# Score tile ahead of the value products in one step of six, in an attention and MLP kernel

### What is the reference?

```python
q_bits = (np.einsum('bhsd,dk->bhsk', q, proj) > 0)   # k_bits likewise; buckets from the bits
...
mask = q_bucket[:, :, :, None] == k_bucket[:, :, None, :]
scores = scale * np.matmul(q, k.transpose(0, 1, 3, 2))
scores = np.where(mask, scores, -1000000000.0)
scores = scores - np.max(scores, axis=-1, keepdims=True)
attn = np.exp(scores)
attn = attn / (np.sum(attn, axis=-1, keepdims=True) + 1e-09)
return np.matmul(attn, v).astype(np.float32)
```

### What was edited?

In the step kt = LAG = 3 TensorE now computes the score tile first and the value products after it. In the steps kt = 1 and 5 the order stays. No instruction is added or taken away, and no other engine's order changes.

```diff
+                    n = 3 * u + SCORES_AHEAD + kt // 2
+                    scored = kt % 2 == 1 and not (end and n >= 0)
+                    if scored and kt == LAG:
+                        score_tile(p, n)
                     if not (first and m < LAG):
                         values(p, m - LAG)
-                    n = 3 * u + SCORES_AHEAD + kt // 2
-                    if kt % 2 == 1 and not (end and n >= 0):
+                    if scored and kt != LAG:
                         score_tile(p, n)
```

### What did one profiled run look like?

The page is one execution under the profiler, slowest core; times in us unless marked ns, Lnnn a source line. Parts: engine busy times, 40 slices in busy tenths (PEclk is TensorE's granted clock), DMA queues, the critical chain, the costliest instruction groups (busy, mean ns, idle before and its releaser), DMA issues.

```text
span 758.9 us, 12645 instructions
## 1 busy us (share of the span) xinstructions
PE 725.2 (96%) x3996; PEld 645.6 (85%) x3996; DVE 406.8 (54%) x787; ACT 344.7 (45%) x728; POOL 172.5 (23%) x198
## 2 busy tenths in 40 slices
PE   6789999999999989999999999999999999999998
PEld 6578887888788878989888888988899899898997
DVE  2699989898989986556463654422311131113111
ACT  1578788887878787333332445323111111111110
POOL 2243525253353577000000036425000000000000
PEclk9699999999999999999999999999999999999999
DMA  5685665545565410000001024203120020001001
GB/s 125 138 193 136 130 145 122 118 111 118 119 142 121 102 51 1 1 0 1 6 0 60 0 61 135 80 21 100 42 84 0 1 83 0 0 0 42 1 1 41
DMA packets 58352, 49.95 MB, mean 66 GB/s; under 512 B 33872, under 2 KB 48720, under 8 KB 57296
## 3 DMA queue, kind: packets, MB, share of 16 engines
q1 hardware_dynamic: 58320, 49.53, 25.7%
HBM read 23.57 MB, written 3.15 MB: 35 GB/s over the span
## 4 chain that ended last, share of the span: by engine, by line
PE 81%; DVE 10%; issue 5%; ACT 2%; SPq 1%; DMA 1%; DVEq 0%; ACTq 0%
PE psum L597 72%; PE psum L613 8%; DVE chunks L1104 4%; DVE row_min L1130 4%; SPq L326 1%; PE psum L778 1%; DVE exp_args L1137 1%; ACT oT L904 1%; ACT chunks L912 1%; DVE denom L1149 0%; DMA chunks<-bits 0%; DMA proj_in<-in_proj_dram 0%; ACT x L931 0%; DVE res L1343 0%; ACT chunks L904 0%
## 5 line engine op out<-in xcount | busy, mean ns | idle before, releaser
L597 PE MATMUL psum<-chunks 128*128 128x512 f32 (+4 forms) x1200 | 254.7, 360 | 5.0 <-DMA chunks<-bits 2.9
L597 PEld LDWEIGHTS psum<-chunks 128*128 128x128 f32 (+1 forms) x1200 | 214.2, 190 | 30.0 <-ACT x L931 3.2
L1325 DVE SCALAR_TENSOR_TENSOR al<-psum,ah 128x384 fp32r<-128x384 f32 x64 | 35.7, 558 | 201.2 <-ACT ah L1082 201.2
L597 PE MATMUL psum<-uTh,chunks 128*128 128x384 f32 x512 | 141.6, 339 | 0.0
L1104 DVE TENSOR_TENSOR chunks<-psum,chunks 128x384 fp32r<-128x384 f32 x240 | 128.6, 552 | 14.5 <-ACT chunks L904 12.5
L1082 ACT ACTIVATE ah<-psum 128x384 fp32r<-128x384 f32 x64 | 31.5, 492 | 221.4 <-PE psum L597 221.4
L597 PE MATMUL psum<-chunks,v_split 128*128 128x384 f32 x384 | 113.4, 377 | 12.2 <-ACT oT L904 8.4
L597 PE MATMUL psum<-chunks,ah 128*128 128x512 f32 x384 | 121.9, 399 | 0.0
L613 PE MATMUL psum<-ident,x 128*128 128x128 f32 x672 | 108.8, 278 | 5.3 <-DVE chunks L1104 3.3
L463 POOL TENSOR_TENSOR chunks<-raw,chunks 128x512 f32 (+4 forms) x48 | 67.4, 1430 | 183.0 <-ACT chunks L904 181.7
L931 ACT ACTIVATE x<-psum,exp_args 128x768 f32<-128x768 f32 x96 | 96.2, 1002 | 26.1 <-DVE exp_args L1137 26.0
(11 more groups left out here) (79 smaller groups left out, 582.8 us busy)
## 6 DMA issues: line engine op xcount, KB each, us to landing
chunks<-chunks SPq DMA_DIRECT2D x16, 576.0 KB, 4.8
raw<-in_moe_w_ch_dram SPq DMA_DIRECT2D x32, 256.0 KB, 2.8
chunks<-chunks SPq DMA_DIRECT2D x16, 384.0 KB, 6.3
x<-in_q_dram SPq DMA_DIRECT2D x16, 192.0 KB, 2.9
x<-in_k_dram SPq DMA_DIRECT2D x16, 192.0 KB, 3.7
vn<-in_v_dram SPq DMA_DIRECT2D x16, 192.0 KB, 3.5
chunks<-chunks SPq DMA_DIRECT2D x16, 192.0 KB, 6.6
out_dram<-res SPq DMA_DIRECT2D x12, 256.0 KB, 2.1
```

Of the source, the lines that this page charges most:

```text
L597: return nc.tensor.matmul(dst, a, b, start=start, stop=stop)
L1325: nc.vector.scalar_tensor_tensor(out=al[:, f % 2, :], in0=bank(f % 2, HALF), scalar=0.0, in1=ah[:, f % 2, :].bitcast(F32), op0=ALU.max, op ...
```

### How fast was the old version?

| quantity | before |
|---|---|
| median of 3 runs | 760.69 us |
| the profiled execution | 760.6 us |
| its span | 758.9 us |
| mean granted TensorE clock | 0.991 |
| TensorE busy (PE) | 725.2 us, 96% |
| VectorE busy (DVE) | 406.8 us, 54% |
| ScalarE busy (ACT) | 344.7 us, 45% |
| GpSimd busy (POOL) | 172.5 us, 23% |
| PE idle before value products (384 products, whole span) | 12.2 us, 8.4 of it ended by the copy to `oT` |
| idle of DVE before the row minima (96) | 21.6 us |
| idle of ACT before the exponentials (96) | 26.1 us |

### Faster or slower?

Run time went down by 0.6%.

The changed kernel takes 756.41 us (median of 7 runs, 755.94 to 756.76) beside 760.46 us (median of 7, 760.14 to 764.13): a ratio of 0.994, 95% interval 0.9924 to 0.9956, so 4.05 us less, 0.53%. The profiled execution took 756.61 us with a span of 754.9 us, 4.0 us less than before, at the same mean granted clock of 0.991.

What follows compares the result with a forecast made beforehand. The prediction took PE, busy some 93% of the attention, to set the pace, with VectorE close behind and DMAs limiting the long waits' block; 1.5 + 3.7 = 5.2 us saved gave 755.5 us, between 751.5 and 759.5.

Steps and rivals of the forecast that it cites:

- Not all of it reaches the end: Attention, step kt = 3: of 11.2 us of waits for the copy to `oT`, only 5.2 us shorten the kernel.
- the seven long waits of 1.01 us: One `oT` wait in each of seven rounds, some 7 us together; 1.5 us of them was let through.
- Three DMAs move the split parts of the coming heads, and TensorE's gain turns into a longer wait behind them: DMAs starting at 154.97, ahead of the changed step, keep their end; PE's gain becomes mostly longer waiting at 163.68.
- the wait of 0.31 us: PE at 163.68, behind the moved split parts: said to wait for VectorE's low parts because of the DMAs.
- A wait of 0.24 us vanishes; one of 1.01 us shrinks to about 0.15: Value products' waits for `oT` in step kt = 3: the score tile, 0.86 us of PE, fills the gap.
- 4.2 us lie where PE sets the pace, 3.7 us of them are kept: The `oT` waits outside the seven long ones, 11.2 - 7 = 4.2 us: kept in most part, 3.7 us.
- The way to the slower side: Score tile beginning a head delays value products 0.6 us in 16 places: 770 us without any gain; slower, chance 0.04.

### Why was the prediction right?

The measured 756.41 us lies in the range (751.5 to 759.5) and 0.9 us above the predicted 755.5; 4.05 us were gained where 5.2 were forecast. That is 0.53%, only just "faster by over 0.5%", the outcome that had the largest chance. The parts of the argument fared differently. (The four output blocks of a round are u = -2, -1, 0 and 1, each of six steps kt = 0 to 5; the change acts in step kt = 3 of each.)

**The main cause.** TensorE sets the pace in the block u = -1 of a round, and there the score tile of 0.86 us now fills the time in which the value products waited for ScalarE's copy to `oT`. With the score tile put ahead in that block alone the kernel took 757.73 us beside 760.65, so this one block of four carries 2.9 of the 4.05 us. Behind that step TensorE waited for nothing before the change: from 167.10 to 171.56 us it was busy all of the 4.46 us, so what is gained ahead of it stays.

**"Not all of it reaches the end": right, and by more than forecast.** The prediction let 1.5 us through of the seven long waits of 1.01 us in the block u = -2. With the score tile ahead in that block alone the kernel took 760.72 us beside 760.65 (ratio 1.0001, 0.9992 to 1.001): nothing came through.

**Three DMAs move the split parts of the coming heads, and TensorE's gain turns into a longer wait behind them: the wrong limit.** That wait stayed at 0.29 us (0.31 before). The gain was lost ahead of it, at VectorE, in the step right behind the changed one. In the kernel before, three stretches of 10 us, the busy time of each engine (PE, PEld, DVE, ACT, POOL), the second of them holding most of this block and the first steps of u = -1 (columns: stretch and its length, busy time of each engine with its instructions, granted clock, DMA share, GB/s):

```profile
145.00:155.00 10.00, 10.00 (x69) 9.38 (x68) 8.57 (x17) 7.37 (x16) 3.04 (x4) 1.00 0.37 83
155.00:165.00 10.00, 8.68 (x58) 7.16 (x57) 9.84 (x18) 8.10 (x18) 6.46 (x7) 1.00 0.81 189
165.00:175.00 10.00, 9.47 (x66) 8.57 (x65) 9.66 (x23) 9.43 (x22) 1.11 (x2) 1.00 0.21 52
```

VectorE is busy 9.84 of 10 us there and TensorE only 8.68, and putting TensorE's work in another order didn't shorten that stretch. VectorE is full because tiny instructions are held while GpSimd splits weights. The changed kernel, same round, has two of them in this block:

```profile
152.00 1.10 DVE L1140 SCALAR_TENSOR_TENSOR exp_args<-row_min 128x2 f32<-128x2 f32 x1
...
153.85 3.05 POOL L463 TENSOR_TENSOR chunks<-raw,chunks 128x1024 f32 x2 [0.18 <-POOL chunks L460]
...
154.83 1.41 DVE L1152 TENSOR_SCALAR denom<-row_sum 128x3 f32<-128x3 f32 x1
```

Both usually take 0.16 us (the median in the attention), so some 2.2 us of a round are lost. There is a third, which the prediction's reading of the wait of 0.31 us passed over. In the kernel before, ahead of that wait at 163.68:

```profile
162.16 0.99 DVE L1137 SCALAR_TENSOR_TENSOR exp_args<-row_min 128x2 f32<-128x2 f32 x1
...
163.08 0.54 DVE L1104 TENSOR_TENSOR chunks<-psum,chunks 128x384 fp32r<-128x384 f32 x1
```

The low part at 163.08, for which TensorE waited there, isn't the one made from moved parts (that one is on L1112). It stood behind an argument instruction of 0.99 us, beside which GpSimd was splitting the values of a coming head (a group of 1.02 us from 162.12). So this wait, too, was for a held VectorE and not for the DMAs. With the splitting of the weights moved out of the block u = -2 the two instructions of that block were back at 0.16 us, the unchanged kernel's wait for `oT` fell from 1.01 to 0.34 us, and the hold went along with the splitting (1.89 us for the argument instruction in its new place). Only then did the DMAs become the limit, with ScalarE waiting 1.96 us for them instead of 0.77. So they stand about 0.4 us a round behind VectorE's limit: 9.57 us from their start to the value products in the changed kernel, 9.14 us with the two holds of u = -2 gone. Both limits were there; the prediction named the second. The Trainium skill says, in "SBUF — State Buffer", in the part on the two separate sides of SBUF, that VectorE and GpSimd share a pair of ports under an exclusive lock, which a VectorE instruction needs when it runs in a two-port mode, or when it has two SBUF inputs and the GpSimd instruction reads SBUF, and that the loser waits for the whole instruction. The traces agree for the exponential's arguments, which read two SBUF operands (0.16 us to 1.10 and 1.89), and for the low parts and row minima, which read PSUM and keep their 0.5 to 0.56 and 0.95 us. The denominator reads one SBUF operand and was held all the same (0.16 to 1.41 us); which of the two cases it falls under no run here shows.

**"A wait of 0.24 us vanishes; one of 1.01 us shrinks to about 0.15": under and over.** The short one is worth twice its row. From the transposes ahead of it to those behind it TensorE took 1.90 us before (164.88 to 166.78) and takes 1.39 us now (163.07 to 164.46), so 0.51 us. The row of the weight load shows it:

```profile
165.61 0.30 PEld L597 LDWEIGHTS psum<-chunks,v_split 128*128 128x128 f32 x2 [0.48 <-ACT oT L904]
```

Where the long one stood, TensorE now waits 0.43 us ahead of the score tile, and 0.57 us behind it. It is true that the exponential which frees the score buffer stands ahead of the copy in ScalarE's order, but ScalarE ran late with both, since that exponential had itself waited 0.73 us for the held arguments.

**"4.2 us lie where PE sets the pace, 3.7 us of them are kept": the sum held because two errors met.** The other three blocks held more than the rows said (0.5 us each in u = -1 and u = 0, for 0.24 and 0.29 listed), and not all of it was kept: in u = 0 the lead rose from 2.18 to 2.69 us and fell back to 2.24 at the transposes of `xn`, whose wait for VectorE grew from 0.48 to 0.87 us. VectorE was busy 4.68 of the 4.88 us from 171.56 to 176.44 before, with three low parts in a row. But a full VectorE alone doesn't tell where a gain is lost: from 163.68 to 171.56, around the changed step of u = -1, it was busy 7.62 of 7.88 us, and there some 0.4 of 0.5 us stay. What tells these three blocks of the round apart, read from the traces, is whether TensorE already waited for VectorE close behind the changed step, before the change. In u = -2 it did, one step behind:

```profile
158.65 0.31 PEld L613 LDWEIGHTS psum<-ident,oT 128*128 128x128 f32 x3 [0.21 <-DVE chunks L1104]
```

In u = 0 it did at the transposes of `xn` (0.48 us), two steps behind; in u = -1 no row shows such a wait. Another 0.10 us of a round comes between there and the next round's u = -1. How the 1.1 us that u = -1 doesn't explain divide among the other blocks and the first and last rounds was read from the traces, not run by itself.

**The way to the slower side didn't come.** It had the score tile that begins a head waiting for moved parts and bits ahead of the value products. Waits for `chunks<-bits` rose only from 2.9 us (one wait) to 3.7 us (two), 0.9 us of it once, at 53.68 us, where a wait of 0.97 us for `oT` had stood; none of the later rounds shows one.

### What carries over to other kernels?

When an engine waits, and independent work can be put ahead of the waiting instruction, do so; but price it by what comes behind it: look for the next place where the same engine already waits for another one that is full. In this kernel the gain went no further than there: such a wait, of only 0.21 us, stood one step behind the wait of 1.01 us that was worth nothing. The busy share of the other engine is a hint and no more: VectorE was busy 98% around the block that gave nothing (8.05 of 8.22 us) and 97% around the one that gave most (7.62 of 7.88). The longest wait may be the one that is worth nothing, because it is only the shadow of the engine that sets the pace, while a short one with no wait behind it is kept. For TensorE read the idle time of the weight load beside that of the matmul, and ask of a tiny VectorE instruction that takes several times its usual length what GpSimd is doing at that moment.

### What did the runs show of the hardware that was not expected?

TensorE loses more at a wait than the idle time of the matmul's row says: 0.24 us idle on the PE row, 0.48 us on the weight load's, and 0.51 us in the distance between the neighbours. The hold of VectorE by GpSimd isn't confined to one instruction pair: the argument instruction took 1.03 us in the kernel before, 1.10 in the changed one and 1.89 where it met the splitting at its start, for work of 128 x 2 elements; moving 5.5 us of GpSimd work by one block made a round 1.3 to 1.5 us longer with no instruction added.
